# First key norm in halves with ScalarE's root, masks in two parts, low halves on GpSimd, and a later maximum over partitions

### What does this kernel compute?

```python
k_n = k / (np.linalg.norm(k, axis=-1, keepdims=True) + 1e-06)
for t in range(S):
    kt, vt, bt = (k_n[:, :, t], v[:, :, t], beta[:, :, t, None])
    y[:, :, t] = np.einsum('bhd,bhde->bhe', q[:, :, t], state)
    v_old = np.einsum('bhde,bhd->bhe', state, kt)
    state = state + bt[:, :, :, None] * np.einsum('bhd,bhe->bhde', kt, vt - v_old)
...
h = x @ w_in                                  # 384 -> 2048
x = (h * (1.0 / (1.0 + np.exp(-h)))) @ w_out  # 2048 -> 384
...
logits = x @ w_gate
logits = logits - logits.max()
P = np.exp(logits)
for _ in range(8):
    P /= P.sum(1, keepdims=True) + 1e-09
    P /= P.sum(0, keepdims=True) + 1e-09
    P *= N / E
for e in range(E):
    h = np.maximum(x @ w1[e], 0.0)
    out += P[:, e:e + 1] * (h @ w2[e])
```

### What was edited?

The keys of unit 0 are loaded ahead of beta, and those of unit 1 from ScalarE's queue. The first norm is done for each of the two units alone, with ScalarE's square root in the place of GpSimd's power, after a one-element square root that has the table loaded. GpSimd builds the masks of levels 0 and 1, raises the semaphore that the diagonal blocks wait for, and then builds the other four. The low part of A for units 0 to 3 goes from VectorE (two pieces of 512 columns) to GpSimd (one of 1024). The low halves of the dense layer's weights go to GpSimd as well, as a plain subtraction, and ScalarE scales the staged weights in place for it. The maximum over the partitions stands behind the three low sums of the first block.

```diff
+        def k_loaded(u):
+            return s_k_first[u.p] if u.k == 0 else s_k_loaded[u.k % 2]
+
+        def scaled_units(u):
+
+            return u.n + 1 if u.k == 0 else u.k + 2
...
+        FIRST_LEVELS = 2
+
+        FIRST_UNITS = 4
...
             load_k(unit(0))
-            load_k(unit(1))
+            sp.dma_start(beta_rows[:, :], beta.rearrange("b h s -> (b h) s")).then_inc(s_beta_raw, 16)
             load_q(unit(0))
...
-            def level_masks():
-
+            def level_masks(levels):
+
+                lev, n_ = slice(levels.start, levels.stop), len(levels)
                 for r in HALVES:
-                    const(nc.gpsimd.tensor_copy(ident_h[r, :], ident16[r, r]))
-
+                    const(nc.gpsimd.tensor_tensor(lmask[r, lev], blocks[r, lev, r],
+                                                  blocks[r, levels.start + 1:levels.stop + 1, r], ALU.subtract))
+                    const(nc.gpsimd.tensor_tensor(lmask[r, lev], lmask[r, lev],
+                                                  lower[r, r].unsqueeze(1).to_broadcast([HC, n_, HC]), ALU.mult))
+                    const(nc.gpsimd.tensor_tensor(lmask[r, lev], lmask[r, lev],
+                                                  ident_h[r, :].unsqueeze(1).to_broadcast([HC, n_, HC]), ALU.add))
+                pool.sem_inc(s_consts, 1)
+
+            def first_mask():
                 for r in HALVES:
-                    for dst, lev, half_ in ((zmask[r].unsqueeze(1), slice(0, 1), upper), (lmask[r], slice(0, LEV), lower)):
-                        n_ = lev.stop
-                        const(nc.gpsimd.tensor_tensor(dst, blocks[r, lev, r], blocks[r, 1:n_ + 1, r], ALU.subtract))
-                        const(nc.gpsimd.tensor_tensor(dst, dst, half_[r, r].unsqueeze(1).to_broadcast([HC, n_, HC]),
-                                                      ALU.mult))
-                        const(nc.gpsimd.tensor_tensor(dst, dst, ident_h[r, :].unsqueeze(1).to_broadcast([HC, n_, HC]),
-                                                      ALU.add))
-                pool.sem_inc(s_consts, 1)
+                    const(nc.gpsimd.tensor_tensor(zmask[r], blocks[r, 0, r], blocks[r, 1, r], ALU.subtract))
+                    const(nc.gpsimd.tensor_tensor(zmask[r], zmask[r], upper[r, r], ALU.mult))
+                    const(nc.gpsimd.tensor_tensor(zmask[r], zmask[r], ident_h[r, :], ALU.add))
...
+            def low_a(x):
+                pool.wait_ge(s_ah, x.n + 1)
+                nc.gpsimd.tensor_tensor(al[x.p3][:, :, :], a32[:, :, :], ah[x.p3][:, :, :],
+                                        ALU.subtract).then_inc(s_al, 2)
...
+            def low_weights(i, lev):
+                pool.wait_ge(s_w_scaled, i * LEV + lev + 1)
+                part = weight_part(lev)
+                nc.gpsimd.tensor_tensor(wf[i][:, 1, part], stage_w[:, part], wf[i][:, 0, part],
+                                        ALU.subtract).then_inc(s_m1_lo, 1)
...
+            for r in HALVES:
+                const(nc.gpsimd.tensor_copy(ident_h[r, :], ident16[r, r]))
+            block_masks(range(1, FIRST_LEVELS + 1))
+            first_mask()
+            level_masks(range(0, FIRST_LEVELS))
+            block_masks(range(FIRST_LEVELS + 1, LEV))
+            level_masks(range(FIRST_LEVELS, LEV))
             first = unit(0)
+            pool.wait_ge(s_beta_ok, 2)
             beta_k(first)
             low_kb(first)
+            low_a(first)
...
+                    if x and s == 4 and x.n < FIRST_UNITS:
+                        low_a(x)
                     if x and s == 6:
                         low_kb(x)
+                    if (n, s) in SPLITS:
+                        low_weights(*SPLITS[n, s])
...
-            pool.wait_ge(s_lmax_part, 1)
-            nc.gpsimd.partition_all_reduce(lmax[:, 1:2], lmax[:, 0:1], 128, RMAX).then_inc(s_lmax_step, 1)
-            pool.wait_ge(s_lmax_step, 1)
-            nc.gpsimd.tensor_scalar(lmax[:, 2:3], lmax[:, 1:2], -1.0 / (SX * SWG), None, ALU.mult).then_inc(s_lmax_all, 1)
...
+            def largest_logit():
+                pool.wait_ge(s_lmax_part, 1)
+                nc.gpsimd.partition_all_reduce(lmax[:, 1:2], lmax[:, 0:1], 128, RMAX).then_inc(s_lmax_step, 1)
+                pool.wait_ge(s_lmax_step, 1)
+                nc.gpsimd.tensor_scalar(lmax[:, 2:3], lmax[:, 1:2], -1.0 / (SX * SWG), None, ALU.mult).then_inc(s_lmax_all, 1)
...
                 for j in range(JQ - 1):
                     low_sums(blk, j)
+                if blk == 0:
+                    largest_logit()
...
-            act.wait_ge(s_k_loaded[0], 32)
+            u = unit(1)
+            act.dma_start(k_in[:, 0, H:2 * H, 0:D], rows(k, u)).then_inc(k_loaded(u), 16)
+
+            def first_root(i):
+                act.wait_ge(s_norm_sq, i + 1)
+                cols = slice(i * H, (i + 1) * H)
+                nc.scalar.activation(norm[:, 1, cols], norm[:, 0, cols], ACT.Sqrt).then_inc(s_first_root, 1)
+
+
+            act.wait_ge(s_warm, 1)
+            nc.scalar.activation(warm[:, :], warm[:, :], ACT.Sqrt)
+            first_root(0)
+            first_root(1)
...
+                act.wait_ge(s_m1_hi, i * LEV + part.stop // (2 * WE // LEV))
+                nc.scalar.activation(stage_w[:, part], stage_w[:, part], ACT.Copy,
+                                     scale=(SWI, SWO)[i]).then_inc(s_w_scaled, 1)
...
+            def first_squares(i):
+                dve.wait_ge(s_k_first[i], 16)
+                rows_ = slice(i * H, (i + 1) * H)
+                nc.vector.tensor_tensor(ksq[:, rows_, :], k_in[:, 0, rows_, 0:D], k_in[:, 0, rows_, 0:D],
+                                        ALU.mult).then_inc(s_squares, 1)
+                dve.wait_ge(s_squares, i + 1)
+                nc.vector.tensor_reduce(norm[:, 0, rows_], ksq[:, rows_, :], AX.X, ALU.add).then_inc(s_norm_sq, 1)
...
+                dve.wait_ge(s_first_root, i + 1)
+                link(nc.vector.tensor_scalar(col[2], col[1], 1e-18, None, ALU.max))
+                link(nc.vector.reciprocal(col[3], col[2]))
+                link(nc.vector.tensor_tensor(col[4], col[3], col[0], ALU.mult))
+                link(nc.vector.tensor_tensor(col[5], col[4], col[1], ALU.add))
+                link(nc.vector.tensor_scalar(col[6], col[5], 0.5, 1e-6, ALU.mult, ALU.add))
+                nc.vector.reciprocal(col[7], col[6]).then_inc(s_inverse, 1)
+                dve.wait_ge(s_inverse, i + 1)
+                nc.vector.tensor_tensor(k_in[:, 0, rows_, 0:D], k_in[:, 0, rows_, 0:D],
+                                        col[7].unsqueeze(2).to_broadcast([128, H, D]), ALU.mult).then_inc(s_khat, 1)
...
+                if u.n == 0 and lev == FIRST_LEVELS:
+                    dve.wait_ge(s_consts, 4)
...
-            def low_weights(i, lev):
-                dve.wait_ge(s_m1_hi, i * LEV + lev + 1)
-                part = weight_part(lev)
-                low_part(wf[i][:, 1, part], stage_w[:, part], (SWI, SWO)[i], wf[i][:, 0, part]).then_inc(s_m1_lo, 1)
...
-            squares(0)
-            sum_squares(0)
-            normalise_first()
+            first_squares(0)
+            first_squares(1)
+            normalise_first(0)
+            betas()
+            normalise_first(1)
...
-            low_a(first, GROUPS[1])
...
-                    if e and s == 2:
+                    if e and s == 2 and e.n >= FIRST_UNITS:
...
-                    if x and s == 5:
+                    if x and s == 5 and x.n >= FIRST_UNITS:
...
-                    if (n, s) in SPLITS:
-                        low_weights(*SPLITS[n, s])
```

More of the change, by code:

```diff
@@ L111, in deltanet_moe @@
             half = ab("half", [128, UB * H], F32)
+            warm = ab("warm", [128, 1], F32)
             kh = [ab(f"kh{i}", [128, NP, C], F16) for i in range(3)]
@@ L192, in deltanet_moe @@
         s_gate_done = sem("gate_done")
+        s_k_first = [sem(f"k_first{i}") for i in range(2)]
         s_k_loaded = [sem(f"k_loaded{i}") for i in range(2)]
@@ L199, in deltanet_moe @@
         s_root = sem("root")
+        s_warm = sem("warm")
+        s_first_root = sem("first_root")
         s_norm_step = sem("norm_step")
@@ L254, in deltanet_moe @@
         s_m1_lo = sem("m1_lo")
+        s_w_scaled = sem("w_scaled")
         s_l1_done = sem("l1_done")
@@ L349, in x2_part, with rows @@
             return x2[:, part.block, lo, m_, part.cols]
+        def rows(src, u):
+            return src[u.b, :, u.c * C:(u.c + 1) * C, :].rearrange("h s d -> s h d")
+        def k_loaded(u):
+            return s_k_first[u.p] if u.k == 0 else s_k_loaded[u.k % 2]
+        def scaled_units(u):
+            return u.n + 1 if u.k == 0 else u.k + 2
         HALVES = (slice(0, HC), slice(HC, C))
@@ L401, in _ @@
         def _(sp):
-            sp.dma_start(beta_rows[:, :], beta.rearrange("b h s -> (b h) s")).then_inc(s_beta_raw, 16)
-            def rows(src, u):
-                return src[u.b, :, u.c * C:(u.c + 1) * C, :].rearrange("h s d -> s h d")
             def load_k(u):
```

(59 more changed lines are left out.)

### What did one profiled run look like?

One profiled execution on the slowest core, in us unless ns is written; L12 is line 12 of the kernel. 1 busy time (PEld: TensorE's weight loads), 2 busy tenths in 40 slices (PEclk: granted clock), 3 DMA queues, 4 the chain that ended last, 5 costly groups with the idle time before them and its releaser, 6 DMA issues.

```text
span 2204.1 us, 58674 instructions
## 1 busy us (share of the span) xinstructions
PE 2115.0 (96%) x25270; PEld 1601.7 (73%) x25270; DVE 1596.3 (72%) x3313; ACT 1005.2 (46%) x1889; POOL 701.1 (32%) x636
## 2 busy tenths in 40 slices
PE   3699999999999989999999999999999999999999
PEld 2578888888888857776667777766677776666776
DVE  6977878777775357777777777777777777777666
ACT  3666666666665433344343333443433334434333
POOL 5133333333332412353321332332232232232112
PEclk9899999999999999999999999999999999999999
DMA  3311111110100200000000000000000000000000
GB/s 96 85 23 22 24 24 24 24 24 18 20 17 6 87 1 30 1 30 29 1 30 30 1 2 29 30 2 30 30 1 30 30 1 30 30 1 1 30 29 30
DMA packets 92834, 54.21 MB, mean 25 GB/s; under 512 B 75776, under 2 KB 89088, under 8 KB 92192
## 3 DMA queue, kind: packets, MB, share of 16 engines
q1 hardware_dynamic: 89712, 44.14, 7.2%
q10 hardware_dynamic: 2864, 6.30, 0.8%
HBM read 45.72 MB, written 4.72 MB: 23 GB/s over the span
## 4 chain that ended last, share of the span: by engine, by line
PE 83%; DVE 9%; POOL 4%; issue 2%; ACT 1%; DMA 0%; SPq 0%; DVEq 0%; POOLq 0%
PE pC L809 17%; PE pM L799 16%; PE pA L809 9%; PE pM L722 8%; PE pZ L799 8%; PE pP L799 8%; PE pM L708 4%; PE pX L809 4%; PE pP L530 2%; POOL norm L931 2%; DVE a L1332 1%; PE pX L553 1%; PE pC L502 1%; PE pZ L557 1%; DVE ad L1355 1%
## 5 line engine op out<-in xcount | busy, mean ns | idle before, releaser
L1018 POOL TENSOR_TENSOR mid<-s,mid 128x1024 f16<-128x1024 f32 x144 | 306.5, 2129 | 976.9 <-ACT mid L1241 976.8
L809 PE MATMUL pC<-wop,mid 128*128 128x192 f16 x4608 | 396.5, 246 | 0.0
L799 PE MATMUL pM<-x,wop 128*128 128x512 f16 x1728 | 388.6, 379 | 0.0
L809 PEld LDWEIGHTS pC<-wop,mid 128*128 128x128 f16 x4608 | 381.8, 98 | 0.0
L799 PEld LDWEIGHTS pM<-x,wop 128*128 128x128 f16 x1728 | 169.0, 98 | 203.7
L1230 ACT ACTIVATE h<-pP 128x512 f32<-128x512 f32 x96 | 57.3, 597 | 510.8 <-PE pP L799 510.8
L1241 ACT ACTIVATE mid<-s 128x1024 f16<-128x1024 f32 x192 | 203.0, 1057 | 145.7 <-DVE s L1628 144.1
L708 PE MATMUL pM<-x,mid 128*128 128x256 f16 x1728 | 209.8, 274 | 24.3 <-DVE g L1437 22.0
L952 POOL TENSOR_TENSOR mid<-g,mid 128x256 f16<-128x256 f32 x192 | 141.9, 745 | 268.3 <-ACT mid L1128 267.6
L809 PE MATMUL pA<-wop,mid 128*128 128x192 f16 x2304 | 207.7, 247 | 7.3 <-DVE mid L1606 7.3
L809 PEld LDWEIGHTS pA<-wop,mid 128*128 128x128 f16 x2304 | 193.4, 98 | 19.9 <-issue 6.1
(11 more groups left out here) (227 smaller groups left out, 3609.5 us busy)
## 6 DMA issues: line engine op xcount, KB each, us to landing
stage<-in_moe_w SPq DMA_DIRECT2D x15, 1536.0 KB, 6.8
k_in<-in_k SPq DMA_DIRECT2D x24, 192.0 KB, 3.4
x<-in_q SPq DMA_DIRECT2D x24, 192.0 KB, 2.7
v_in<-in_v SPq DMA_DIRECT2D x24, 192.0 KB, 2.7
out<-mid SPq DMA_DIRECT2D x12, 384.0 KB, 2.4
x<-in_moe_w_in ACTq DMA_DIRECT2D x1, 3072.0 KB, 11.4
x<-in_moe_w_out ACTq DMA_DIRECT2D x1, 3072.0 KB, 12.8
wop<-in_moe_w SPq DMA_DIRECT2D x1, 1536.0 KB, 10.1
```

Source lines behind the costliest of these rows:

```text
L799: ins = pe.matmul(dst[:, :], a, b, start=kd == 0 and m_ == 0, stop=kd == KD - 1 and m_ == 2)
L809: ins = pe.matmul(bank_[:, i * DH:(i + 1) * DH], a, b, start=start and i == 0 and j == js[0] and m_ == 0, stop=stop and i == 1 and j == js ...
L1018: nc.gpsimd.tensor_tensor(aop[:, 1, S1:, j, :], s32[:, g % 2, :, :], aop[:, 0, S1:, j, :], ALU.subtract).then_inc(s_s_lo, 1)
```

### What were the times without the change?

| | |
|---|---|
| median of 3 runs | 2206.8 us (2204.64 to 2207.24) |
| the profiled execution | 2205.78 us, span 2204.1 us |
| TensorE busy | 2115.0 us (96%) |
| VectorE busy | 1596.3 us (72%) |
| ScalarE busy | 1005.2 us (46%) |
| GpSimd busy | 701.1 us (32%) |
| TensorE busy in 0 to 27 us, 27 to 46 us, 46 to 64 us | 3.97, 7.88, 13.98 us |

### What did the forecast say?

The prediction took TensorE's matmuls as the bound from about 115 us and VectorE as the pace until 109 us. Gains of 7.5 + 8 + 5.5 = 21 us gave 2185.8 us, range 2178 to 2196 us.

### What happened to the run time?

New time over old: 0.9982, so close to no change.

The changed kernel takes 2201.87 us (median; 2200.38 to 2203.3) against 2205.57 us before, in the same sessions. The ratio is 0.9982 with a 95% interval of 0.9975 to 0.9989: faster by 3.7 us. The forecast was 2185.8 us, 21 us under the 2206.8 us that were then known.

What follows compares the result with a forecast made beforehand.

Steps and rivals of the forecast that it cites:

- the start: Up to the first diagonal blocks: masks released near 17 us, keys there about 3 us earlier, both arriving together; 7.5 us gained.
- the maximum of the logits: At 783 us: GpSimd's maximum, which held the low sums by 7.11 us, costs nothing behind them; 5.5 us gained.
- the moves onto GpSimd: Until 109 us: low halves and A's low parts, some 20 us, leave VectorE, which sets the pace; 8 us gained.
- The rival in the forecast: Before 110 us: sixteen GpSimd operations, 34 us, delay the second norm and low parts; about 2213 us; chance of slower 0.02.

### Why was the prediction wrong?

The forecast was 2185.8 us, 21 us under the kernel before and made of three gains: 7.5 us at the start, 8 us from moving low halves from VectorE to GpSimd, and 5.5 us at the maximum of the logits. Measured were 2201.9 us against 2205.6 us, a gain of 3.7 us: the moves onto GpSimd lost 7.4 us, mainly because they held VectorE up on the path, and this ate most of what the other two parts gave.

- **The moves onto GpSimd: 8 us gain forecast, 7.4 us lost.** This is the step that failed and the main cause of the small gain. The argument was that VectorE sets the pace of the first 110 us, so that taking some 20 us off it must help. The work did leave VectorE (its busy time from 80 to 120 us fell from 35.9 to 30.2 us), and yet the dense layer's first product began 2.7 us later. With the low parts of A and the low halves of the weights both put back on VectorE the kernel took 2194.5 us instead of 2201.9 us. With only the weights put back it still took 2201.9 us; with only A's low parts put back, 2198.2 us. So each move alone costs time (7.4 and 3.7 us by these medians, the second 2.4 us by the ratios to the kernel before), and the two together cost no more than the first alone.
- **How A's low parts lose it.** GpSimd's low part of A and VectorE's diagonal blocks of A wait for the same high half, so they start together, and the blocks are the next step of the doubling chain. The blocks took 2.69, 2.68 and 4.43 us for units 1 to 3, against 0.85 us. With one more wait, so that GpSimd began only when the blocks were written and all work stayed where the change had put it, they took 0.85 us again and the kernel took 2197.9 us: 4.0 us of the loss were this collision (3.2 us as read at the high half of unit 5). With only A's low parts on GpSimd the lag against the kernel with neither there grew step by step, read at the starts of A's high halves: 2.2 us at unit 1, 3.8 at unit 2, 5.6 at unit 3 and 7.5 at unit 4 (104.97 against 97.51 us). Each of the three later steps is 1.6 to 1.9 us, about what one stretched pair of blocks costs (2.69 - 0.85 = 1.84 us). The first step, 2.2 us, is as long as the first unit's low part (2.1 us), which stands in GpSimd's queue ahead of the second norm's root that VectorE waits for before the masks of unit 1.
- **What held the blocks.** The blocks (`ah` and `ident_h`, both in SBUF) ended 0.28 us after GpSimd's operation in all three cases, while VectorE's masking of a product out of PSUM took its usual 0.69 us at 40.86 us, with GpSimd's two low halves running (40.51 to 45.63 us). The Trainium skill, "SBUF — State Buffer", section "Who interferes with whom", says that a VectorE instruction with two inputs in SBUF contends with a GpSimd instruction that reads SBUF. It calls the pair of ports that they share an exclusive lock. The trace agrees with both, by the numbers above.
- **The weights: a loss at three places.** With only them on GpSimd the kernel was 2.4 us slower than with neither (2.7 us at the high half of unit 5). At unit 1 it was 2.2 us late (36.96 against 34.76 us), with one operation of 2.1 us in front of the second root, and 0.9 us of this were recovered at unit 2. Between units 3 and 4 the lag grew by 0.7 us: there two GpSimd low halves met two VectorE low halves with two inputs in SBUF, which took 1.59 and 2.63 us instead of 0.68 us each. At the end of the start TensorE's first product waits for the last low half, which now goes through ScalarE's scaling and a slower engine; that wait was 3.7 us, against 1.7 us with both kinds on VectorE, and the lag grew by another 0.8 us. The forecast had counted the work per engine and not the length of this last path.
- **What the moves can give.** With the extra wait the step from unit 1 to unit 2 took 17.6 us, where it took 19.1 us with both kinds of low halves on VectorE. These 1.5 us are the most that the runs show of the forecast 8 us, and the later steps gave them back. Unit 1 was itself 2.3 us late there, so that it is not shown whether VectorE's relief gave them or slack behind a late unit.
- **The start: 7.5 us forecast, 3.8 us measured.** The step to the first diagonal blocks was right, with 8.5 us against 7.5 us. That this is handed on unit by unit was wrong. Unit 1 hangs on another chain: VectorE's masks of unit 1 stand in its queue behind the reciprocal of the second norm, and that waits for GpSimd, whose queue still holds all six mask levels, the product of beta and the keys, and a root of 3 to 3.9 us, whatever order the masks are in. With both kinds of low halves on VectorE this came to 3.8 us at unit 1 and stayed 3.8 to 4.0 us up to the end of attention. When the product of beta and the keys was moved ahead, a wait of ScalarE fell from 8.9 to 0.7 us and unit 1 came no earlier.
- **The maximum over the partitions: 5.5 us forecast, 7.6 us measured.** With this part alone the kernel took 2198.3 us against 2205.9 us (7.4 us between the end of attention and the end of the kernel, in the traces). The mechanism was right, and its size was short. TensorE's idle time alone was 5.7 us, in one gap. Behind it the granted clock was 0.50 until about 802 us, and the first 48 matmuls took 6.3 us, against 4.0 us at the full clock with the change: 2.3 us more. The forecast of 5.5 us left no room for these.
- **The measured terms close.** 2205.9 - 7.6 (maximum, from its own run) - 3.8 (norm and masks, read at unit 5) = 2194.5 us, which is what the kernel with only those parts took. The 7.4 us of the moves are the difference from there to 2201.9 us, and so no check of their own. The rival in the forecast named the right mechanism in part, GpSimd's in-order queue holding the second norm, but priced it at 2213 us and did not see the collision. The forecast counted the moves as gain because it read VectorE's high busy share (21.5 of 23 us) as the limit, and did not ask which operation of VectorE would run at the same time as the one moved.

What stays open: how the 7.4 us divide exactly. With the extra wait 4.0 us came back, and about 3.3 us are then left against the kernel with both on VectorE (2197.9 and 2194.5 us). The lag between these two is 2.3 us at unit 1, 0.8 us at units 2 and 3, 1.5 us at unit 4, 3.0 us at the first product and 3.6 us at unit 5. So the delay of the second norm had mostly been recovered by unit 2, and what is left arose later, where the weights' low halves meet VectorE's and at the wait for the last of them; no run takes these two apart, nor ScalarE's scalings from GpSimd's subtractions.

### What carries over to other kernels?

Before moving an operation from VectorE to GpSimd, look at what releases it: if the same event releases a VectorE operation on the critical chain with two inputs in SBUF, the two start together and the chain pays for most of GpSimd's operation (here 1.8 us of 2.1). Placing the moved operation behind the critical one with a wait helps (here one wait, worth 4.0 us), and it has to stay out of the queue ahead of anything the chain needs from GpSimd; even so the kernel was faster here without the moves (2194.5 against 2197.9 us). A high busy share alone doesn't say that an engine sets the pace. When an early step gets faster, look for the next one's own chain before handing the gain on; and test the parts of a bundled change one by one, as here the later maximum alone (2198.3 us) was better than the whole change (2201.9 us).

### What did the runs show of the hardware?

- GpSimd's maximum over partitions is recorded with 0.38 us, but the next instruction, which waits for it, began 7.5 us after its start in the kernel before (783.13 to 790.62 us) and 7.8 us after with the change (803.55 to 811.37 us). Its cost is in the idle time behind it, labelled as issue, and not in its busy time.
- The blocking works in both directions: GpSimd's mask operations of 0.66 us took up to 1.53 us when VectorE ran low halves with two inputs in SBUF beside them.
- That the other engine is busy was not enough; it mattered what it did. GpSimd's power over 128x16 took 2.96 us with VectorE idle (7.35 us in the kernel before) and 2.94 us when it began while VectorE masked a product out of PSUM (71.96 us), but 3.87 us when it began just after a VectorE low half of 1.22 us (28.00 and 27.84 us, in the kernel with both kinds of low halves on VectorE).
